# Second key grams ahead of the fused weight product, output products behind state products, and a later scaling of solutions in a fused delta-rule and mixture kernel

**Profiler page.** The page is one execution under the profiler, slowest core; times in us unless marked ns, Lnnn a source line. Parts: engine busy times, 40 slices in busy tenths (PEclk is TensorE's granted clock), DMA queues, the critical chain, the costliest instruction groups (busy, mean ns, idle before and its releaser), DMA issues.

```text
span 493.4 us, 21402 instructions
## 1 busy us (share of the span) xinstructions
PE 450.5 (91%) x9729; PEld 323.8 (66%) x9729; DVE 244.4 (50%) x499; ACT 227.9 (46%) x408; POOL 188.4 (38%) x329
## 2 busy tenths in 40 slices
PE   4674899998999999999999999999999999999982
PEld 3243467776777777687677777676787777754442
DVE  3899586355553647346284345644362422144123
ACT  1313455553645555655455565554564464224112
POOL 1001499811588403886028880178830000000000
PEclk9965999999999999999999999999999999999997
DMA  8999305320004400054000641000080094699949
GB/s 205 383 243 336 87 3 112 104 49 5 3 19 113 132 5 3 3 131 130 4 3 4 125 116 24 3 4 4 3 337 9 3 356 160 241 418 425 420 169 372
DMA packets 21002, 64.96 MB, mean 132 GB/s; under 512 B 2352, under 2 KB 3760, under 8 KB 20016
## 3 DMA queue, kind: packets, MB, share of 16 engines
q1 hardware_dynamic: 20208, 62.71, 38.7%
q10 hardware_dynamic: 704, 0.89, 0.7%
HBM read 58.87 MB, written 4.72 MB: 129 GB/s over the span
## 4 chain that ended last, share of the span: by engine, by line
PE 71%; DVE 10%; POOL 8%; DMA 5%; issue 3%; SPq 1%; ACT 0%; DVEq 0%; POOLq 0%
PE pA L1201 19%; PE pB L1201 18%; PE pKY L1103 4%; POOL prep_slab L486 4%; DMA step_slab<-e_dram 4%; POOL prod_p L485 4%; PE pD L1137 3%; PE pKY L1152 3%; PE pKY L1118 3%; PE pT L1219 3%; PE pG L1219 3%; PE pD L1227 2%; DVE prep_slab L820 2%; DVE prod_p L819 2%; DMA arena<-kq_dram 2%
## 5 line engine op out<-in xcount | busy, mean ns | idle before, releaser
L485 POOL TENSOR_TENSOR prod_p<-prep_slab 128x30 f32<-128x30 f32 (+9 forms) x150 | 75.4, 502 | 42.4 <-DVE prep_slab L812 31.5
L745 DVE TENSOR_TENSOR arena<-a_sb,pB 128x512 f32<-128x512 f32 x41 | 28.1, 686 | 120.3 <-PE pB L1201 120.2
L486 POOL TENSOR_TENSOR prep_slab<-prep_slab,prod_p 128x30 f32<-128x30 f32 (+9 forms) x150 | 82.4, 549 | 11.8
L524 ACT ACTIVATE step_slab<-pKY 32x384 f32<-32x384 f32 x92 | 44.3, 482 | 32.8 <-PE pKY L1152 31.1
L1201 PE MATMUL pB<-whi,xhi 128*128 128x512 f32 x135 | 55.8, 414 | 0.0
L1201 PE MATMUL pB<-whi,xlo 128*128 128x512 f32 x135 | 53.2, 394 | 0.0
L1201 PE MATMUL pB<-wlo,xhi 128*128 128x512 f32 x135 | 53.2, 394 | 0.0
L1201 PE MATMUL pA<-whi,xhi 128*128 128x512 f32 x135 | 51.4, 436 | 0.0
L1201 PE MATMUL pA<-wlo,xhi 128*128 128x512 f32 x135 | 47.0, 399 | 0.0
L1201 PE MATMUL pA<-whi,xlo 128*128 128x512 f32 x135 | 46.1, 397 | 0.0
L466 POOL TENSOR_TENSOR arena<-arena,nrm 128x1152 f32<-128x1152 f32 (+1 forms) x11 | 21.1, 1914 | 45.7 <-DVE prep_slab L834 45.0
(11 more groups left out here) (284 smaller groups left out, 889.1 us busy)
## 6 DMA issues: line engine op xcount, KB each, us to landing
arena<-e_dram SPq DMA_DIRECT2D x7, 1536.0 KB, 14.6
arena<-kq_dram SPq DMA_DIRECT2D x44, 192.0 KB, 5.6
late_w<-e_dram SPq DMA_DIRECT2D x4, 1536.0 KB, 10.7
arena<-kv_dram SPq DMA_DIRECT2D x6, 768.0 KB, 5.2
arena<-kv_dram SPq DMA_DIRECT2D x24, 192.0 KB, 5.9
arena<-w3t_dram SPq DMA_DIRECT2D x2, 2048.0 KB, 19.2
arena<-w_dram SPq DMA_DIRECT2D x1, 4096.0 KB, 13.9
out_dram<-late_w SPq DMA_DIRECT2D x6, 576.0 KB, 5.4
```

What stands on the lines that cost most here:

```text
L485: link(nc.gpsimd.tensor_tensor(pv, a, x, ALU.mult))
L486: link(nc.gpsimd.tensor_tensor(dst, dst, pv, ALU.add))
L524: nc.scalar.activation(xs[quad(b), :], pKY[quad(quarter(g, b) ^ 1), bank(g, b), 0:DM], ACT.Copy).then_inc(y_done, 1)
L745: nc.vector.tensor_tensor(ab_tile(s, p)[:, half * HF:(half + 1) * HF], a_sb[:], up_bank(t, half, 1), ALU.mult).then_inc(ab_done, 1)
```

**Timings so far.**

| what | value |
|---|---|
| time, median of 3 runs | 496.45 us (495.29 to 496.72) |
| profiled execution, own time | 495.12 us, its span 493.4 us |
| TensorE busy | 450.5 us, 91% of the span |
| VectorE, ScalarE, GpSimd busy | 244.4, 227.9, 188.4 us |
| granted TensorE clock, mean | 0.969 of full |
| chain that ended last | TensorE 71%, VectorE 10%, GpSimd 8%, DMA 5% |

**Task.**

```python
# delta rule, B=4, H=8, S=768, D=48
k_n = k / (norm(k) + 1e-6)
for t in range(S):
    y[t] = q[t] @ state
    state += beta[t] * outer(k_n[t], v[t] - k_n[t] @ state)
# gated product on the 3072 x 384 result
h = ((x @ w1) * (x @ w2)) @ w3 @ w_out              # 1024 wide inside
# soft mixture, 8 experts x 4 slots
logits = h @ phi
slot_input = softmax_columns(logits).T @ h
slot_out[e] = relu(slot_input[e] @ e1[e]) @ e2[e]
out = softmax_rows(logits) @ slot_out
```

**Change tried.** The keys of iteration 1 are loaded ahead of w3, and its grams are made ahead of the products with w3. Three products with the identity, which stood behind the grams and waited on VectorE's last links of the first solution, now stand between the two products with w3 and wait for nothing. The first step's `y_step` waits for P's copy, and the high parts of w1 and w2 are made in six pieces by ScalarE between its other work, no longer in two. In ten steps (`Y_BESIDE`) `y_step` stands right behind `state_step`. In the first steps of iterations 1 to 4 the `up` products are dealt out between the other groups by a table. The scaling of a solution moves from the fourth step of the iteration before to the first step of its own, between `x_low` and `turn_back`; the first Newton step moves behind the step's second `ab_mul`, and `col_max` goes into the set-up of the next systems.

```diff
--- before.py
+++ after.py
@@ -40,6 +40,11 @@
 COLMAX_LINKS, ROWSM_LINKS = 4, 4
 INIT_MACC = 7
 KM_COPIES = 3
+
+Y_BESIDE = (2, 5, 7, 9, 10, 11, 14, 17, 19, 21)
+
+
+SPREAD = {1: (2, 6, 4, 6, 4, 7, 2, 5), 2: (5, 4, 4, 5, 4, 4, 4, 6), 3: (5, 2, 8, 4, 4, 4, 4, 5), 4: (3, 4, 5, 6, 4, 7, 2, 5)}
 
 
 def landed(k):
@@ -361,9 +366,9 @@
                 sp.dma_start(*kq_piece(0, 0, i, 0)).then_inc(kq_first[i], 16)
             sp.dma_start(phi_sb[:], phi.rearrange("(c p) f -> p c f", p=128)).then_inc(phi_in, 16)
             sp.dma_start(wot_raw, wot.rearrange("(c p) f -> p c f", p=128)).then_inc(wot_in, 16)
+            reload_kq(1, 1)
             load_w3t(0)
             load_w3t(1)
-            reload_kq(1, 1)
             load_kv(0, 0)
             sp.dma_start(w_raw[0], w1.rearrange("(c p) f -> p c f", p=128)).then_inc(w12_in[0], 16)
             sp.dma_start(w_raw[1], w2.rearrange("(c p) f -> p c f", p=128)).then_inc(w12_in[1], 16)
@@ -593,9 +598,9 @@
                 pt_copy(0, i)
 
 
-            def w_high(i):
+            def w_high(i, c):
                 act.wait_ge(w12_in[i], 16)
-                nc.scalar.activation(whi[:, i], w_raw[i], ACT.Copy).then_inc(whi_done, 1)
+                nc.scalar.activation(whi[:, i, c], w_raw[i][:, c], ACT.Copy).then_inc(whi_done, 1)
 
             def part_out(i, rows_):
                 act.wait_ge(part_ps, i + 1)
@@ -608,14 +613,13 @@
             nc.scalar.activation(wp_sb[:].rearrange("p a b -> p (a b)"), pK[:, 0:FC * NS], ACT.Copy).then_inc(wp_done, 1)
             for r in range(2):
                 key_merge(1, r)
+            for i in range(STEPS):
+                gram_out(1, i, first_gram[1][i])
+                pt_copy(1, i)
             part_out(2, 128)
             part_out(3, 128)
             act.wait_ge(p_ps, 1)
             nc.scalar.activation(P_sb[:].rearrange("p a b -> p (a b)"), pY[:, 0:FC * NS], ACT.Copy).then_inc(p_done, 1)
-            for i in range(STEPS):
-                gram_out(1, i, first_gram[1][i])
-                pt_copy(1, i)
-            w_high(0)
 
             def body(n, p, k):
                 for s in range(STEPS):
@@ -625,7 +629,9 @@
                     if g == 0:
 
                         z_out(g)
+                        w_high(0, 0)
                         y_out(g)
+                        w_high(0, 1)
                         continue
 
                     def gram_out_at(i):
@@ -634,7 +640,8 @@
 
                     x_high(t)
                     if g == 1:
-                        w_high(1)
+                        w_high(0, 2)
+                        w_high(1, 0)
                     if s == 2 and fin:
                         e_out(n - 1)
                     if g > 1:
@@ -644,6 +651,9 @@
                     if 1 < g < NT - 1:
                         key_merge(g + 1, 0)
                     a_out(t, 0)
+                    if g == 1:
+                        w_high(1, 1)
+                        w_high(1, 2)
                     gram_out_at(0)
                     gram_out_at(1)
                     z_out(g)
@@ -797,7 +807,7 @@
                 for i in range(3):
                     newton(n, i)
 
-            def set_up_rest(n, p, k):
+            def set_up_rest(n, p, k, between=None):
                 link = Link(dve, prep_link, prep_base(n) + ROOT_LINKS)
                 link(nc.vector.tensor_scalar(sys_s[:, 2], sys_s[:, 1], 1e-6, None, ALU.add))
                 nc.vector.transpose(nrm[p][:].rearrange("p a b -> p (a b)"), sys_s[:, 2]).then_inc(nrm_done, 1)
@@ -807,6 +817,8 @@
                     dve.wait_ge(beta_in, 16 * 2 * B)
                 link(nc.vector.tensor_tensor(sys_s[:, 4], sys_s[:, 0], beta_sb[:, n], ALU.mult))
                 link(nc.vector.tensor_scalar(sys_s[:, 5], sys_s[:, 4], -1.0, None, ALU.mult))
+                if between is not None:
+                    between()
                 if not is_first(n):
                     dve.wait_ge(pool_link, pool_base(n) + 1)
                 link(nc.vector.tensor_tensor(X[:], At[:], sys_s[:, 5].unsqueeze(2).broadcast_to([128, C, C]), ALU.mult))
@@ -841,7 +853,7 @@
 
             def w_low(half, i):
 
-                dve.wait_ge(whi_done, i + 1)
+                dve.wait_ge(whi_done, KC * (i + 1))
                 dve.wait_ge((a_ps, ab_ps)[i], half + 1)
                 fc = slice(half * HF, (half + 1) * HF)
                 for c in range(KC):
@@ -945,17 +957,19 @@
                     if t > 0:
                         x_low(t)
                     if s == 0:
+                        scale(n)
                         turn_back(n, p)
                     if s == 1 and fin and prep:
                         newton(n + 1, 2)
                     r_rows(g, p, s, n)
                     if s == 1 and fin and prep:
-                        set_up_rest(n + 1, q, k)
+
+                        set_up_rest(n + 1, q, k, lambda: col_max(n - 1))
                     if g == 1:
                         first_pt(0, 1, STEPS)
                     if g == 2:
                         w_low(1, 0)
-                    if s == 1 and fin:
+                    if s == 1 and fin and not prep:
                         col_max(n - 1)
                     if s == 2 and fin:
                         row_softmax_a(n - 1)
@@ -977,11 +991,9 @@
                     if s == 0 and prep:
                         set_up(n + 1, q, k)
                         mask_at(3)
-                        newton(n + 1, 0)
-                    if s == 3 and prep:
-                        scale(n + 1)
                     ab_mul(t, ts, 1, tp)
                     if s == 0 and prep:
+                        newton(n + 1, 0)
                         newton(n + 1, 1)
                     if g == 2:
                         first_pt(1, 0, STEPS)
@@ -1203,6 +1215,20 @@
                 if k1 == 3 * KC:
                     last.then_inc((a_ps, ab_ps)[w], 1)
 
+            def in_parts(t):
+
+                done = [0]
+
+                def more(count):
+                    while count > 0:
+                        part, k0 = divmod(done[0], 3 * KC)
+                        k1 = min(3 * KC, k0 + count)
+                        up(t, part // 2, part % 2, None, k0, k1)
+                        done[0] += k1 - k0
+                        count -= k1 - k0
+
+                return more
+
             def ab_turn(t, s, p, half, grams_before):
 
                 pe.wait_ge(ab_done, t * 2 + half + 1)
@@ -1276,8 +1302,19 @@
             pe.wait_ge(macc_done, INIT_MACC)
             pe.wait_ge(part_done, 2)
             add_parts(pK, 32 * KC, wp_ps)
+            pe.wait_ge(gs_done, STEPS)
+            pe.wait_ge(pt_raw, STEPS)
+            for r in range(2):
+                pe.wait_ge(kq_in[1][r], keys_landed(1, 0))
+            apart(pe, pe_passed)
+            for pair in range(2):
+                gram_products(1, pair, first_gram[1][2 * pair:2 * pair + 2])
             pe.wait_ge(wp_done, 1)
             for i in range(2):
+                if i == 1:
+
+                    for _ in range(3):
+                        mm(pK[:], ident[:], Macc[:, 0:HF], start=True, stop=True)
                 pe.wait_ge(w3t_in[i], 16)
                 for c in range(FC):
                     g = c % 4
@@ -1287,19 +1324,6 @@
             pe.wait_ge(part_done, 4)
             add_parts(pY, 128, p_ps)
 
-            pe.wait_ge(gs_done, STEPS)
-            pe.wait_ge(pt_raw, STEPS)
-            for r in range(2):
-                pe.wait_ge(kq_in[1][r], keys_landed(1, 0))
-            apart(pe, pe_passed)
-            for pair in range(2):
-                gram_products(1, pair, first_gram[1][2 * pair:2 * pair + 2])
-            pe.wait_ge(p_done, 1)
-
-            for sem_, i in ((r_done, 1), (x_link, 1), (x_link, 2)):
-                pe.wait_ge(sem_, i)
-                mm(pK[:], ident[:], Macc[:, 0:HF], start=True, stop=True)
-
             def body(n, p, k):
                 q = 1 - p
                 k1 = k if p == 0 else k + 1
@@ -1313,6 +1337,7 @@
                     tp = q if s == 0 else p
                     if g == 0:
                         solve_rows(g, p, s, n)
+                        pe.wait_ge(p_done, 1)
                         y_step(g, p, s)
                         x_turn(g)
                         up(g, 0, 0)
@@ -1338,42 +1363,47 @@
                         ab_turn(t - 1, (s - 2) % STEPS, q if s <= 1 else p, 1, had if s == 0 else made)
                     if s == 0 and prep:
 
-                        up(t, 0, 0, None, 0, 5)
+                        more, spread = in_parts(t), SPREAD[n]
+                        more(spread[0])
                         grams(n + 1, q, k1, 0, 0, t)
-                        up(t, 0, 0, None, 5)
+                        more(spread[1])
                         grams(n + 1, q, k1, 0, 1, t)
-                        up(t, 0, 1, None, 0, 4)
+                        more(spread[2])
                         solve_rows(g, p, s, n)
-                        up(t, 0, 1, None, 4)
```

(49 more changed lines are left out.)

**Effect.** New time over old: 0.9917, so faster.

The changed kernel took 490.88 us (median of 4 runs, 490.4 to 491.28) beside 495.87 us (median of 4 runs, 494.14 to 496.72) for the kernel before. The ratio is 0.9917, with a 95% interval of 0.9888 to 0.9947: faster by 2.6 to 5.6 us. Its profiled execution took 491.07 us, with a span of 489.3 us.

The account below looks back on a forecast made before the run. From about 60 us TensorE was taken to bound the kernel, with a second path through GpSimd's solve ahead of that. 496.4 - 2.0 (start) - 2.3 (output products) = 492.1 us, range 489.6 to 495.3.

Parts of the forecast that it names:

- 2.0 (start): Start, first step of iteration 1: grams and identity products made early keep up to 3.4 us, taken as 2.0 us.
- 2.3 (output products): Ten later steps: nine products take 2.06 us in one piece, 2.29 us when split; 10 x 0.23 = 2.3 us gained.
- the dealing: Dealt-out products in four first steps: same number of splits, so counted as zero.
- head start: At the start: first solve product some 3.5 us sooner, as 3.6 us of identity products ran behind 48 us.
- the low clock: At the start: TensorE idle ahead of 48 us may run its first steps at the lower clock, so 2.0 us taken.
- Scaling later: First steps: adds about 1.3 us to VectorE ahead of the solve product, mostly within its slack.

**Why the prediction of 492.1 us came out, and which of its terms did not.**

**The total.** The forecast was 496.4 - 2.0 (start) - 2.3 (output products) = 492.1 us, range 489.6 to 495.3; measured were 490.88 us and a ratio of 0.9917 (0.9888 to 0.9947). Direction and total held. That the total did is in part luck: of the two terms, 2.0 us for an earlier start gave nothing, and what the sum held at zero or not at all, the dealing and the column maximum, gave 3.0 us.

**The main cause: three re-orderings in the loop, which stays TensorE-bound from 60 us on.** They are the output product right behind the state product, the new dealing of the `up` products, and the column maximum ahead of the next set-up's last product. With all three undone, and the start and the scaling left as changed, the kernel took 494.93 us, a ratio of 1.0 (0.9969 to 1.0031) to the kernel before. Their sizes are read from the traces, by the kernel's steps (24, four to an iteration; a step runs from its key and query product to the next one's), as the times of the kernels with one part undone lie too close together:

- *Output products right behind the state products: 2.8 us, forecast 2.3.* This step of the prediction held. It read 2.06 us for nine products in one piece and 1.39 + 0.90 us when split. With only this part undone the ten steps were 2.8 us longer, 0.28 each: 0.23 by the split, as read, and 0.05 at the turn behind.
- *Dealing of the `up` products in the first steps of iterations 1, 3 and 4: about 2.0 us, forecast zero.* The prediction counted the splits, found their number unchanged and stopped. What changed was TensorE's idle inside runs of small products that no semaphore explains. In one trace of the kernel before, steps 4, 12 and 16 hold 0.78 us of it in the middle of a state product, and 1.24, 0.57, 0.33 and 1.23 us in gram products, 4.2 us in all; a second trace has 2.2 us. Over the four traces with the old dealing the mean is 3.3 us, over the four with the new one 1.6. The first steps of iterations 1 to 4 took 78.9 us on average over the four traces with the new dealing (78.3 to 79.2), and 81.25 and 80.4 us with the dealing alone, and with the loop's three parts, undone. These pieces stood in the chain of waits of the kernel before; the prediction left them out.
- *Column maximum ahead of the next set-up's last product, with the first Newton step later: 1.0 us net, in no term of the prediction.* In the second step of an iteration the state product waits for exponentials that come behind this maximum. Steps 5, 9, 13 and 17 took 61.4 us before and 60.4 with both moves made and the output products undone. With the maximum alone put back they took 63.9 instead of 59.5, with 3.8 us of idle ahead of the state product that ends 0.10 us behind the exponentials each time. The later Newton step moves VectorE's work behind it back by 0.8 us. With it and the old place of the maximum, and the output products as before too, the four steps took 63.4 us, 2.0 longer than in the kernel before. That the Newton step is what cost this is read from the traces; no run put it alone back.

**The start: 0.1 us, forecast 2.0.** This term failed at its head start. The forecast had the first solve product some 3.5 us sooner, since 3.6 us of identity products lay behind 48 us. That reading was too large to begin with: those five products began at 47.2 us, the solution was turned by 47.9 and the solve product started at 50.8, so 2.9 us were to be had at most. The solve product then started 1.5 us sooner on average (49.2 against 50.7 us). What held it was TensorE's own order: with the grams made early, TensorE stood still twice in the middle of them, for 2.5 to 5.0 us and for 4.4 us, where it had stood still once, for 5.8 to 6.4 us. The products with w3 and the sum of their parts came behind. In the profiled execution of the changed kernel the solution was turned by 47.6 us, and the solve product had to wait until that sum was through, at 48.95. Only in the trace with the shortest standstill (2.5 us) did TensorE wait for the turned solution, for 0.41 us.

The rest of the head start went to the clock. TensorE's stretch from there to the first state product, 7.0 to 7.2 us with the old start, was 7.1 us in three traces with the new one and 9.5 and 10.8 us in two. In the profiled execution of the changed kernel the granted clock was 0.50 from 50 to 58 us, where it was 1.00 before, and six matmuls took 5.11 us instead of 2.84. The prediction named the low clock and charged 1.5 us for it against 3.5 us of head start; the head start was 1.5 us and the charge 1.2 on average, which left 0.3 us at the first state product and 0.1 at the next step. With the start alone put back the kernel took 490.61 us, a ratio of 0.991 (0.9879 to 0.9941) to the kernel before, the same as with it. Why the clock fell in two traces of five is open: the identity products had run in 46.2 to 50.8 us, right ahead of the first step, and moved forward they no longer lead into it, but in three traces the clock stayed at 1.00 without them.

**Scaling later: no gain or cost that the traces can tell.** It was taken to fit into VectorE's slack, and it did: TensorE waited 0.2 us at most ahead of a solve product. The four first steps with the scaling moved and the dealing old average 80.8 us beside 81.1 before; of them step 4 was 0.9 us shorter and step 12 0.7 longer, on two traces each. In a second trace of the kernel before, TensorE waited 0.64 us in step 4 for a VectorE product that stood behind the scaling; none of the six traces with the scaling moved has that wait.

**What stays open.** The parts sum to 5.9 us (2.8 + 2.0 + 1.0 + 0.1), the ratio says 2.6 to 5.6 us and the medians 5.0. The profiled execution of the changed kernel lost 1.9 us at its start and so shows 4.1. With the output products alone undone the time rose by 1.0 us and with the column maximum alone undone by 0.4, where the loop in their traces was 2.0 and 3.7 us longer. The start may hide the difference: three of the changed kernel's four runs, the profiled one among them, had a mean granted clock of 0.965 or 0.966, and of the 29 later runs of kernels with the new start five were at 0.967 or below. What its unprofiled runs lost there was not measured. That the idle pieces are waits for code is shown in time only (below); no run took that cause away by itself.

**What to carry to other kernels.**

On an engine that is never idle by its semaphores, count what its own order costs: each output product that split a run of nine large ones cost 0.23 to 0.28 us here, and in runs of small gram products TensorE stood still, up to 1.5 us a time in the loop. For a stage that is made to start earlier, read what else stands ahead of it on its engine, and follow it to its end at either clock: here the head start was 1.5 us and the clock took 1.2 of it back. And when an instruction is moved later on a second engine, look for the wait that its followers feed, and move that one forward in the same change: here the column maximum, worth 4.4 us once the Newton step had been moved.

**What the runs showed of the hardware.**

TensorE's idle pieces in gram products, which the profile puts down to "issue", follow code loading in time. In the start of the kernel before, TensorE stands still for 6.40 us in the middle of one gram sequence:

```profile
44.92 0.32 PE L1087 MATMUL pB<-arena 48*32 48x64 f32 x3 [6.40 <-issue]
```

In that idle stretch the queue q8, of kind "instruction", moved a single packet, which began between 42.2 and 42.6 us. The same row of the changed kernel's DMA queues for 27.6 to 28.0 us:

```profile
q8 instruction: 1, 0.02, 17.0%
```

TensorE's timeline there, and after the next such packet (34.0 to 34.4 us):

```profile
30.48 0.32 PE L1099 MATMUL pT<-arena 48*32 48x64 f32 x3 [4.99 <-issue]
36.95 0.32 PE L1099 MATMUL pB<-arena 48*32 48x64 f32 x3 [4.42 <-issue]
```

Each time it resumes 2.3 to 3.0 us behind the packet's start. In the loop of the kernel before it is alike: packets at 107.5 to 108.0 and 113.2 to 113.6 us, TensorE back at 110.51 and 116.13. Most packets pass without an idle piece, as there are 77 of them in every trace, in the loop one each 5.4 us on average. But the distance is always the same: in the eight traces 39 idle pieces of over 0.25 us, with no semaphore to explain them, end at a gram product, and each ends 2.3 to 2.9 us behind the start of a packet. No view names the engine that a packet is for; that these are TensorE's is read from this distance. The long pieces fell where the DMA engines were full (share above 1.0, against 0.03 around the two in the loop); the loop's were 0.3 to 1.5 us. The Trainium skill (Runtime: NRT & Kernel Launch, "Instruction fetch mechanics") states that a sequencer refills its code in 16 KiB blocks over a DMA queue of its own and that the cost is mostly hidden. The packets of 0.02 MB agree with the block, and most of the 77 refills are hidden, as it says. Those that meet runs of gram products are not: 64 of these with their weight loads are through in 0.8 us, and TensorE stood still for up to 6.4 us.

The clock at the start differed between executions of kernels whose start is the same code. With the new start it was 1.00 from 50 to 54 us in three traces and 0.50 in two, and the same six matmuls took 2.84 us in the three and 4.82 and 5.11 us in the two. In the changed kernel's trace the clock had risen to 1.00 at 42 us and fell again at 49.0, where the first solve product began. The Trainium skill (TensorE: Matmul & The Clock Gate, Part 1) says of the number of matmuls that one kernel runs at the lower clock when it starts that it is "run-variable". These traces agree as to the variation, though theirs is of a later fall of the clock.
